# Moving the first softmax normalisations and the low halves of the first weights from VectorE and ScalarE to GpSimd

**Profiler page.** How to read it: one execution, slowest core, us unless ns; L and a number is a source line. 1 busy time by engine, 2 the same in 40 slices (tenths; PEclk the granted TensorE clock), 3 DMA queues, 4 the chain that set the end, 5 groups by cost and what they waited for, 6 DMA issues and landing times.

```text
span 657.3 us, 9956 instructions
## 1 busy us (share of the span) xinstructions
PE 644.9 (98%) x3688; PEld 599.8 (91%) x3688; DVE 290.6 (44%) x707; ACT 233.3 (35%) x584; POOL 90.1 (14%) x82
## 2 busy tenths in 40 slices
PE   7889999999999999999999999999999999999998
PEld 6779999999999999989898989898989898989896
DVE  5886665577646575612252512252512252512121
ACT  5787665566445564401030401040402040402020
POOL 1353333333333333000000000000000000000000
PEclk9999999999999999999999999999999999999999
DMA  8904230123000030200030300030300030210101
GB/s 332 361 15 171 86 130 1 33 103 122 1 1 1 9 120 33 98 0 1 0 128 1 129 0 1 0 128 0 128 0 0 0 128 0 64 48 0 48 0 48
DMA packets 11425, 40.56 MB, mean 62 GB/s; under 512 B 2304, under 2 KB 2304, under 8 KB 10112
## 3 DMA queue, kind: packets, MB, share of 16 engines
q1 hardware_dynamic: 11392, 40.13, 17.0%
HBM read 37.77 MB, written 2.36 MB: 61 GB/s over the span
## 4 chain that ended last, share of the span: by engine, by line
PE 94%; DVE 3%; ACT 1%; DMA 1%; issue 0%; POOL 0%; DVEq 0%
PE ps L690 25%; PE ps L725 20%; PE ps_pT L690 10%; PE ps_score L690 10%; PE ps_score L725 10%; PE ps L710 8%; PE ps_score L710 4%; PE ps_o L710 4%; PE ps_score L651 1%; PE ps_pT L677 1%; ACT prob L339 1%; PE ps_pT L664 1%; DVE prob L468 1%; DMA unit_in<-in_units 1%; DVE prob L482 1%
## 5 line engine op out<-in xcount | busy, mean ns | idle before, releaser
L428 ACT ACTIVATE hid_hi<-ps 128x384 fp32r<-128x384 f32 x48 | 23.6, 492 | 241.6 <-PE ps L690 241.6
L690 PE MATMUL ps<-xy_hi,wa_hi 128*128 128x384 f32 (+1 forms) x320 | 109.3, 342 | 0.0
L690 PE MATMUL ps<-xy_hi,wa_lo 128*128 128x384 f32 (+1 forms) x320 | 107.3, 335 | 0.0
L690 PE MATMUL ps<-xy_lo,wa_hi 128*128 128x384 f32 (+1 forms) x320 | 107.2, 335 | 0.0
L302 POOL TENSOR_TENSOR sp_c<-sp_e,sp_c 128x384 f32<-128x384 f32 x48 | 64.6, 1345 | 136.1 <-DVE sp_c L498 136.1
L725 PE MATMUL ps<-wb_hi,hid_lo 128*128 128x512 f32 x192 | 74.9, 390 | 0.0
L725 PE MATMUL ps<-wb_lo,hid_hi 128*128 128x512 f32 x192 | 74.9, 390 | 0.0
L725 PE MATMUL ps<-wb_hi,hid_hi 128*128 128x512 f32 x192 | 74.7, 389 | 0.0
L632 DVE SCALAR_TENSOR_TENSOR part<-ps,gate,part 128x512 f32<-128x512 f32 x24 | 18.0, 751 | 104.8 <-PE ps L725 104.8
L690 PEld LDWEIGHTS ps<-xy_hi,wa_hi 128*128 128x128 f32 x320 | 60.1, 188 | 1.6 <-issue 0.2
L690 PEld LDWEIGHTS ps<-xy_lo,wa_hi 128*128 128x128 f32 x320 | 60.1, 188 | 0.4
(11 more groups left out here) (114 smaller groups left out, 1247.1 us busy)
## 6 DMA issues: line engine op xcount, KB each, us to landing
unit_in<-in_units SPq DMA_DIRECT2D x8, 1024.0 KB, 6.9
raw_a<-in_w SPq DMA_DIRECT2D x16, 512.0 KB, 4.1
raw_b<-in_w SPq DMA_DIRECT2D x16, 512.0 KB, 3.9
raw_a<-in_w_in SPq DMA_DIRECT2D x8, 512.0 KB, 7.2
raw_b<-in_w_out SPq DMA_DIRECT2D x8, 512.0 KB, 3.9
out_dram<-part SPq DMA_DIRECT2D x9, 256.0 KB, 2.0
part<-in_units SPq DMA_DIRECT2D x2, 1024.0 KB, 13.1
unit_in<-in_units SPq DMA_DIRECT2D x2, 640.0 KB, 5.3
```

What stands on the lines that cost most here:

```text
L428: act.activation(hid[0][:, f, :], up_banks[f % 4][:, 0:CH], ACT.Relu).then_inc(h_hi, 1)
L690: m = pe.matmul(bank[:, 0:CH], wa[a][:, f, k, :], xy[x][:, bass.ds(c, 1), k, :], start=(k == 0 and i == 0), stop=(k == KT - 1 and i == 2))
```

**Old kernel.**

| | before |
|---|---|
| median of 3 runs, us | 659.3 (658.97 to 660.29) |
| profiled execution, us | 659.3, span 657.3 |
| TensorE (PE) busy, us | 644.9 (98%) |
| VectorE (DVE) busy, us | 290.6 (44%) |
| ScalarE (ACT) busy, us | 233.3 (35%) |
| GpSimd (POOL) busy, us | 90.1 (14%) |
| TensorE busy from 10 to 45 us | 29.0 of 35 |
| TensorE clock granted | 1.0 |

**Task.**

```python
scores = scale * np.matmul(q, k.transpose(0, 1, 3, 2))
scores = np.where((rel >= 0) & (rel < 64), scores, -1e9)
attn = np.exp(scores - max);  attn = attn / (attn.sum + 1e-09);  x = attn @ v      # 1152 tokens x 512
h = x @ w_in                                       # 512 -> 2048
x = (np.maximum(h, 0.0) + np.log1p(np.exp(-np.abs(h)))) @ w_out     # 2048 -> 512
p = domain_probs / (domain_probs.sum(-1, keepdims=True) + 1e-09)
for e in range(4):
    out += p[:, e:e + 1] * (np.maximum(x @ w1[e], 0.0) @ w2[e])    # 512 -> 1024 -> 512
```

**Change tried.** GpSimd normalises the first ten units too, with one instruction for a unit where VectorE needed three. The high parts of four blocks of `wa` are made on VectorE ahead of the row sums of units 4 to 7, their low parts on GpSimd behind units 4, 5, 6 and 9. The other four blocks of `wa` are split in steps 0, 1, 3 and 4 in the same manner. The first eight blocks of `wb` are split in steps 0 to 7 by VectorE (high) and GpSimd (low), where ScalarE and VectorE did it in steps 2 to 9. The order of `x_high` and `x_low` in the first three steps is made that of the later ones, and the waits of the first down product are gathered ahead of it.

```diff
-        FIRST_SPLIT = {3: 0, 4: 1, 5: 2, 6: 3, 9: 4}
-        LATE_SPLIT = {1: 5, 3: 6, 4: 7}
+        UP_HI = {4: (0,), 5: (1,), 6: (2,), 7: (3,)}
+        UP_LO = {4: (0,), 5: (1,), 6: (2,), 9: (3,)}
+        LATE_SPLIT = {0: 4, 1: 5, 3: 6, 4: 7}
...
 (GpSimd)
-            for f in range(len(FIRST_SPLIT)):
+            def up_low(f):
                 pool.wait_ge(wa_hi, f + 1)
                 pool.tensor_tensor(wa[1][:, f, :, :], raw_a[...], f32(wa[0][:, f, :, :]), ALU.subtract).then_inc(wa_lo, 1)
+            for j in range(SCORED):
+                normalise(j)
+                for f in UP_LO.get(j, ()):
+                    up_low(f)
             for k in range(STEPS):
                 lost(k // FT, k % FT)
                 if k + SCORED < N_UNITS:
                     normalise(k + SCORED)
+                if k < FT:
+                    pool.wait_ge(wb_hi, k + 1)
+                    pool.tensor_tensor(wb[1][:, k, :], raw_b[:, k // 2 % 2, k % 2, :],
+                                       f32(wb[0][:, k, :]), ALU.subtract).then_inc(wb_lo, 1)
+                if k in LATE_SPLIT:
+                    up_low(LATE_SPLIT[k])
 (ScalarE)
-                if k < LAG:
-                    x_high(k + WEIGHED)
                 if k + SCORED < N_UNITS:
                     softmax_exp(k + SCORED)
-                if LAG <= k < N_UNITS - WEIGHED:
+                if k + WEIGHED < N_UNITS:
                     x_high(k + WEIGHED)
-                if k in LATE_SPLIT:
-                    act.wait_ge(wa_hi, LATE_SPLIT[k])
-                    split_up(0, LATE_SPLIT[k])
-                if 0 <= k - LAG + 1 < FT:
-                    split_down(0, k - LAG + 1)
 (VectorE, preamble)
             row_inverse(0)
-            normalise_first(0)
             row_inverse(1)
-            normalise_first(1)
             masked_scores(2)
...
+                for f in UP_HI.get(j, ()):
+                    up_high(f)
                 row_inverse(j)
-                normalise_first(j)
-                if j in FIRST_SPLIT:
-                    up_high(FIRST_SPLIT[j])
 (VectorE, steps)
                 relu_ln(n, f)
-                if k < LAG:
-                    x_low(k + WEIGHED)
                 if k + SCORED < N_UNITS:
                     row_inverse(k + SCORED)
-                if LAG <= k < N_UNITS - WEIGHED:
+                if k + WEIGHED < N_UNITS:
                     x_low(k + WEIGHED)
                 activation(n, f)
...
                 if k in LATE_SPLIT:
-                    split_up(0, LATE_SPLIT[k])
-                if 0 <= k - LAG + 1 < FT:
-                    split_down(0, k - LAG + 1)
+                    up_high(LATE_SPLIT[k])
+                if n == 0:
+                    dve.wait_ge(raw_b_in[f // 2 % 2], 16 * (f // 4 + 1))
+                    dve.tensor_copy(wb[0][:, f, :], raw_b[:, f // 2 % 2, f % 2, :]).then_inc(wb_hi, 1)
 (TensorE, first down product)
+                if n == 0 and f == 0:
+                    pe.wait_ge(x_lo, ALT_UNITS)
+                    pe.wait_ge(negmax_done, ALT_SCORED - 1)
...
-                    elif f == 0 and sums[t] is ps_score[1]:
-                        pe.wait_ge(negmax_done, ALT_SCORED - 1)
-                    elif f == 0:
-                        pe.wait_ge(x_lo, ALT_UNITS if sums[t] is ps_o else ALT_UNITS - 1)
```

More of the change, by code:

```diff
@@ L477, in row_inverse @@
                 dve.reciprocal(rinv[:, u % 3, :], rowsum[:, u % 3, :]).then_inc(rinv_done, 1)
[L479 to L484, removed]
             def x_low(u):
```

**Estimate beforehand.** VectorE was taken to set the pace in the first 50 us, with TensorE full behind 60 us. The terms +1.1 - 1.2 + 2.0 gave about +2 us on 659.3: 661.3 us, between 656.8 and 666.0.

**After the run.** Slower: a run takes 0.68% more time than it did.

The changed kernel takes 663.88 us (median of 4, 663.12 to 664.36) against 659.16 us: a ratio of 1.0068, 95% interval 1.0053 to 1.0085. The profiled execution took 663.25 us, its span is 661.5 us against 657.3.

The account below looks back on a forecast made before the run.

Parts of the forecast that it names:

- two engines that block each other: First 50 us: GpSimd and VectorE don't run side by side for free; VectorE's 0.64 us sum ended only when GpSimd's subtraction had finished.
- slower as the likeliest side: Whole kernel: chance 0.50 of slower by over 0.2%, against 0.31 for faster by over 0.2% and 0.19 for within 0.2%.
- the attention units cost +1.1 us: Units 5 to 7: loop 3.2 us against 2.72, about +1.5 us, less some 0.4 from shorter VectorE work before them.
- the 1.2 us wait for the low half of the down weights goes: First MLP steps: down weights are split two steps earlier, so TensorE's single 1.2 us wait goes.
- the queue in the steps costs +2: Steps 0 and 1: two GpSimd subtractions of 1.28 us each delay the correction and normalisation TensorE waits for; +2 us.
- The strongest way to the other side: Attention: VectorE slips short operations into gaps, near 2.3 us a unit; most of 3.6 us and 1.2 us go; about 656 us.

**Why the prediction was right in direction and range, and which terms were not.**

**The direction held, and the mechanism too: two engines that block each other.** I forecast 661.3 us, between 656.8 and 666.0, with slower as the likeliest side, on the ground that GpSimd and VectorE shut each other out, so that work moved to GpSimd comes back as longer VectorE instructions. The kernel went from 659.16 to 663.88 us, 4.7 us where the forecast had 2. The single terms were not right, and they missed in opposite ways: the attention units were put 1.1 us too high and the first MLP steps more than 3 us too low. That the sum stayed inside the range is in part luck.

**The main cause of the loss** is the five low-half subtractions that GpSimd does in steps 0 to 2 of the first MLP, about 1.3 us each; four of them start before the first down product. While they run, VectorE's instructions on SBUF data stand still: its rounding of 384 columns takes 1.04 us instead of 0.35, its low part of the hidden block 1.63 instead of 0.55. VectorE's step grows and it ends the low part of attention unit 10, which the first down product needs, at 47.1 us instead of 42.2. With these five subtractions cut to 8 columns, and VectorE's program unchanged, that low part was done at 43.6 us and the kernel took 658.39 us, 5.5 us less. The starts of VectorE's rounding in steps 0 to 3 show the pace:

| start of the rounding, us | step 0 | step 1 | step 2 | step 3 |
|---|---|---|---|---|
| before | 32.80 | 36.16 | 40.62 | 44.95 |
| changed | 31.86 | 37.01 | 43.23 | 49.08 |
| changed, five subtractions cut down | 31.77 | 36.91 | 41.39 | 45.52 |

A queue effect alone (the softplus correction coming late behind the subtractions) is ruled out as the main cause: with the down blocks' subtractions on VectorE, GpSimd's queue was 1.28 us shorter a step, and unit 10 was still done only at 47.5 us, since VectorE's new subtraction took 1.67 us beside GpSimd's remaining one, and 0.69 us alone. The Trainium skill, "SBUF — State Buffer", section "Who interferes with whom", says that VectorE's copies, casts and `tensor_scalar`, where they run in a mode that uses both ports, and its operations with two SBUF inputs contend with GpSimd for one shared pair of ports; of a two-port instruction it says that whichever side issues first has the pair for the whole instruction and the other is blocked. The traces agree: 0.35 us became 1.04, while VectorE's operations with one PSUM input kept 0.55 us (L502 at 39.51) and 0.35 us (L488 at 17.75) beside a busy GpSimd.

**The step "the attention units cost +1.1 us" was wrong.** I summed a loop for units 5 to 7 of 3.2 us against 2.72. Measured were 2.70 to 2.72 us (the first between the reciprocals at 16.76 and 19.46); the kernel before took 2.63 and 2.64 for the same units, so the three cost 0.2 us and not 1.5. The order of events was as forecast; VectorE in the changed kernel:

```profile
18.02 1.34 DVE L553 CAST wa_hi<-raw_a 128x512 fp32r<-128x512 f32 x1
19.27 0.15 DVE L480 TENSOR_SCALAR rowsum<-rowsum 128x3 f32<-128x3 f32 x1
19.46 0.18 DVE L482 RECIPROCAL rinv<-rowsum 128x3 f32<-128x3 f32 x1
```

GpSimd:

```profile
17.01 0.83 POOL L296 TENSOR_TENSOR prob<-prob,rinv 128x384 f32<-128x384 f32 x1 [1.91 <-DVE rinv L482]
17.80 1.27 POOL L314 TENSOR_TENSOR wa_lo<-raw_a,wa_hi 128x512 fp32r<-128x512 f32 x1
19.72 0.83 POOL L296 TENSOR_TENSOR prob<-prob,rinv 128x384 f32<-128x384 f32 x1 [0.65 <-DVE rinv L482]
```

The cast of 18.02 stands still until GpSimd's low half ends at about 19.07 and is followed at once by the sum. But from start to start the pieces are 0.25 (reciprocal to normalising), 0.79, 1.27, 0.20 (the part of the cast that is left) and 0.19 us. I had added whole durations, 0.32, 0.83, 1.28, 0.42 and 0.4, which overlap at both ends: 0.55 us too much a unit. The transpose of unit 6 came 0.4 us earlier than before, 23.31 against 23.71, and the last up product ahead of the first down product started at 40.20 against 40.11: the preamble neither cost nor gained. With the steps' splits and order as before but for one up block, and only the preamble and the gathered wait of the change kept, the kernel took 659.68 us, a ratio of 1.0006 (0.9996 to 1.0015).

**The step "the 1.2 us wait for the low half of the down weights goes" was right,** and worth nothing by itself: another wait, for the low part of unit 10, stood behind it and grew to 3.0 us.

**The step "the queue in the steps costs +2" was too small, and named the wrong wait.** The steps, net of the 1.2 us, were forecast at +0.8 us. They cost 2.66 us up to the first down product and 1.47 behind it. I expected the correction and the normalisation to come late and the transposes to wait for them; the transposes waited 5.1 us where it was 5.4 before. The first thing missing was the low part of unit 10, for which the change also makes all four quarters of the first down product wait at once: with the waits put back ahead of their quarters the kernel took 662.30 us, 1.6 us less. The second was the clock: behind 2.96 us without work TensorE ran at 1.2 GHz from 48.8 to 52.2 us (0.32 us from one matmul to the next instead of 0.17), which made the next product 1.47 us later. With 14 matmuls that nobody reads put into the wait ahead of the first down product, the second product came 5.94 us behind the first, and the median was 662.88 us; two of four executions had a full mean clock and took 662.05 and 662.35 us, where none of the six executions of the changed kernel had one (0.995 to 0.997). The two amounts, 1.6 and 1.47 us, are not to be added: spreading the waits also keeps the clock up.

**What stays open.** With the splits of the steps back on ScalarE and VectorE, but the new order of the unit parts kept, the kernel still took 661.30 us, 2.1 us more than before; with the order put back too it took 659.68. In the two profiled executions the first down product starts at the same 45.27 us, and both took 659.77 us. The difference of 1.6 us lies in how many executions had a lowered clock, seven of ten against three, and no trace shows one of those.

**The strongest way to the other side** was that VectorE slips its short operations into gaps, 656 us. In attention the unit took 2.70 us and not 2.3, since the cast was held for 1.34 us, and in the steps there were no gaps: VectorE was busy or blocked for 14.9 of the 15 us from 35 to 50.

**What to carry to other kernels.**

By what this kernel shows, work moved from VectorE to GpSimd is relief only where VectorE's instructions of that stretch read PSUM or where one of the two has slack; otherwise count GpSimd's durations into VectorE's time, and look for the last thing that VectorE delivers late, not for what was moved. Sum such a loop by the spacing of starts in the trace and not by whole durations. A wait of TensorE that grew from 1.2 to 3.0 us cost another 1.5 us in clock, so waits are kept with the quarter that needs them and not gathered.

**What the runs showed of the hardware that was not expected.**

- The mean clock was 0.997 or less in some executions of kernels whose wait ahead of the first down product was much shorter than 3 us. With 1.9 us there (the splits of the steps put back) it was so in seven of ten executions, which took about 1.6 us longer than the other three (661.2 to 662.6 against 659.8). With 1.7 us (the order of the unit parts put back too) it was three of ten, and 0.9 us. The kernel before, with 1.2 us, had it in 7 of the 32 executions that ran beside the experiments, and they took 1.0 us longer (660.0 to 660.2 against 659.1). With the five subtractions cut down, and 0.9 us, it was two of ten, and 1.3 us. That this wait is the cause is not shown: where in those executions the clock fell is open, since the profiled ones had 1.00.
- The clock can also fall where attention starts. In the kernel with unread matmuls in the wait it was 0.66 and 0.50 from 10 to 14 us, behind a wait of 1.78 us; in the kernel with splits and order put back it stayed at 1.00 behind a wait of 1.79 us at the same place. The length of the wait alone doesn't decide it.
- An instruction of VectorE that is held up is recorded as running: a cast of 0.42 us had 1.34 us in the trace. VectorE's busy time rose by 0.8 us while it lost 30 instructions, so its busy share hides blocking.
